# Attention and two expert layers: two-tensor steps on VectorE, mask copies on ScalarE, and the first sum of v on TensorE

**Profiler page.** How to read it: one execution, slowest core, us unless ns; L and a number is a source line. 1 busy time by engine, 2 the same in 40 slices (tenths; PEclk the granted TensorE clock), 3 DMA queues, 4 the chain that set the end, 5 groups by cost and what they waited for, 6 DMA issues and landing times.

```text
span 759.2 us, 15799 instructions
## 1 busy us (share of the span) xinstructions
PE 701.4 (92%) x4903; PEld 567.1 (75%) x4904; DVE 490.5 (65%) x960; ACT 342.2 (45%) x564; POOL 195.2 (26%) x263
## 2 busy tenths in 40 slices
PE   4778898799999999999999888999999999999993
PEld 2556666677887788887778676788888888888882
DVE  8889996796689887889888768213436314645110
ACT  4455766543446262646444330124446425555221
POOL 5767874101112112121211001011222221222111
PEclk9987999999999999999999999899999999999997
DMA  9773437787147545447544404314445614651100
GB/s 312 264 252 96 131 86 231 270 314 298 41 154 228 184 133 171 149 155 234 180 152 152 139 15 156 122 44 152 149 152 185 209 41 153 204 203 39 43 28 17
DMA packets 47016, 118.44 MB, mean 156 GB/s; under 512 B 6079, under 2 KB 6079, under 8 KB 46528
## 3 DMA queue, kind: packets, MB, share of 16 engines
q1 hardware_dynamic: 35984, 88.49, 34.9%
q0 software_dynamic: 7200, 22.55, 8.6%
q10 hardware_dynamic: 3792, 6.87, 2.4%
HBM read 100.84 MB, written 18.09 MB: 157 GB/s over the span
## 4 chain that ended last, share of the span: by engine, by line
PE 61%; DVE 19%; issue 9%; ACT 3%; DVEq 2%; POOL 2%; DMA 1%; ACTq 0%; POOLq 0%
PE psum L1243 16%; PE psum L1215 14%; PE psum L1221 8%; PE psum L1248 8%; DVE w_lo L808 4%; PE psum L1230 3%; DVE psum L966 3%; PE psum L1201 2%; PE psum L1144 1%; DVE l_now L966 1%; DMA staged<-in_moe_w 1%; DVE hid_lo L955 1%; PE psum L1064 1%; DVE x_lo L949 1%; PE psum L1178 1%
## 5 line engine op out<-in xcount | busy, mean ns | idle before, releaser
L808 DVE TENSOR_TENSOR w_lo<-staged,w_hi 128x1024 f32 (+1 forms) x128 | 148.1, 1219 | 25.8 <-issue 23.2
L1243 PE MATMUL psum<-w_hi,hid_hi 128*128 128x512 f32 x352 | 141.7, 402 | 4.5 <-ACT hid_hi L651 2.9
L955 DVE TENSOR_TENSOR hid_lo<-psum,hid_hi 128x1024 fp32r<-128x1024 f32 x44 | 53.7, 1220 | 140.6 <-ACT hid_hi L651 140.6
L1215 PE MATMUL psum<-w_hi,x_hi 128*128 128x512 f32 x352 | 142.5, 405 | 1.9 <-ACT x_hi L630 1.6
L1215 PE MATMUL psum<-w_lo,x_hi 128*128 128x512 f32 x352 | 139.9, 398 | 0.0
L1243 PE MATMUL psum<-w_lo,hid_hi 128*128 128x512 f32 x352 | 137.9, 392 | 0.0
L601 ACT ACTIVATE w_hi<-staged 128x1024 f32 (+1 forms) x128 | 125.5, 1049 | 8.2 <-DMA staged<-in_moe_w 5.7
L624 ACT ACTIVATE y_sb<-psum,gate_list 128x512 f32<-128x512 f32 x44 | 30.3, 690 | 201.4 <-PE psum L1248 198.3
L966 DVE CUSTOM_DVE_ANT_0 psum<-y_sb,wg 128x512 f32<-128x512 f32 x168 | 109.8, 724 | 0.0
L1221 PE MATMUL psum<-w_hi,x_lo 128*128 128x512 f32 x352 | 90.0, 398 | 3.4 <-DVE x_lo L949 3.4
L644 ACT ACTIVATE hid<-psum 128x1024 f32<-128x1024 f32 x44 | 45.2, 1028 | 102.0 <-PE psum L1221 101.3
(11 more groups left out here) (189 smaller groups left out, 879.8 us busy)
## 6 DMA issues: line engine op xcount, KB each, us to landing
staged<-in_moe_w SPq DMA_DIRECT2D x128, 512.0 KB, 5.4
y_rows<-y_sb POOLq DMA_DIRECT2D x22, 256.0 KB, 4.7
v_win<-in_v_windows SPq DMA_DIRECT2D x20, 256.0 KB, 2.8
kT<-in_k_cols SPq DMA_DIRECT2D x16, 296.0 KB, 6.7
qT<-in_q_cols SPq DMA_DIRECT2D x16, 288.0 KB, 7.5
x_rows<-x_out ACTq DMA_DIRECT2D x18, 256.0 KB, 3.4
staged<-in_v_alone SPq DMA_DIRECT2D x4, 640.0 KB, 5.5
staged<-in_v_both SPq DMA_DIRECT2D x4, 512.0 KB, 6.7
```

What stands on the lines that cost most here:

```text
L808: w.tensor_tensor(w_lo[:, at], staged[:, c * PIECE:(c + 1) * PIECE], w_hi[:, at].bitcast(F32), ALU.subtract).then_inc(lo_done[half], 1)
L955: w.tensor_tensor(lo, psum[:, 2:4, :], hi.bitcast(F32), ALU.subtract).then_inc(hT_lo, 1)
L1215: m.matmul(psum[:, c, :], x_hi[:, i, :], wt[:, o:o + 512], start=(i == 0 and wt is w_hi), stop=False)
L1243: m.matmul(psum[:, 5, :], hid_hi[:, i, :], wt[:, o:o + DM], start=(i == 0 and wt is w_hi), stop=False)
```

**Timings so far.**

- time, median of 3 runs: 763.08 us (762.79 to 764.11)
- the profiled execution: 760.9 us, span 759.2 us
- PE busy over the span: 701.4 us (92%)
- DVE busy: 490.5 us (65%)
- ACT busy: 342.2 us (45%)
- POOL busy: 195.2 us (26%)
- busy in 80 to 100 us: DVE 19.55, PE 16.83, POOL 16.87, ACT 13.07 us
- busy in 20 to 25 us: DVE 4.44, POOL 4.06, PE 2.45, ACT 0.89 us

**Task.**

```python
q_d = q.reshape(B, H, Sd, factor, D).mean(axis=3)      # factor = 4, Sd = 144
k_d = k.reshape(B, H, Sd, factor, D).mean(axis=3)
v_d = v.reshape(B, H, Sd, factor, D).mean(axis=3)
out_up = np.repeat(sm_attn(q_d, k_d, v_d), factor, axis=2)
mask = np.abs(pos[:, None] - pos[None, :]) < factor
scores = np.where(mask, scale * np.matmul(q, k.transpose(0, 1, 3, 2)), -1000000000.0)
out_local = np.matmul(softmax(scores), v)
x = out_up + out_local                                  # then to (2304, 512)
for e in range(E):                                      # and the same once more
    mask = e_idx == e
    h = np.maximum(x[mask] @ w1[e], 0.0)
    out[mask] = gate_w[mask, None] * eom[mask, e, None] * (h @ w2[e])
```

**Change tried.** The small steps of DVE on the maxima and sums of pooled units multiply by, or add, a tensor of constants instead of an immediate number. ACT makes the three copies of the mask, and DVE writes the edges of the mask in slot 2. In slot 3, PE sums v of the first sequence with eight products with the identity into two banks of PSUM, and DVE copies the sums from there. POOL no longer takes part in the first sum.

```diff
-        for b, slots in ((0, (3, 3, 3)), (1, (6, 6, 7, 7, 8, 8, 9)), (2, (12, 13, 14, 14, 15, 16, 17)),
+        for b, slots in ((0, (3,)), (1, (6, 6, 7, 7, 8, 8, 9)), (2, (12, 13, 14, 14, 15, 16, 17)),
...
+        minus_scale = sb_early("minus_scale", [HALF, 2, 2])
+        eps = sb_early("eps", [HALF, 2, 2])
...
+            act.wait_ge(band_done, 2)
+            a.activation(mask[KS:, 0, 0:KS], mask_hi[KS:, :], ACT.Copy).then_inc(mask_copied, 1)
+            act.wait_ge(mask_copied, 1)
+            a.activation(mask[:, 0, KS:], mask[:, 0, 0:KS], ACT.Copy).then_inc(mask_copied, 1)
+            act.wait_ge(mask_copied, 2)
+            a.activation(mask[:, 1:3, :], mask[:, 0, :].unsqueeze(1).to_broadcast([P, 2, 2 * KS]),
+                         ACT.Copy).then_inc(mask_copied, 1)
...
+            w.memset(minus_scale[:, :, :], -SCALE / FACTOR ** 2).then_inc(consts, 1)
+            w.memset(eps[:, :, :], EPS).then_inc(consts, 1)
...
-                dve.wait_ge(band_done, 2)
+            def mask_edges():
+                dve.wait_ge(mask_copied, 3)
                 lower, higher = slice(0, KS), slice(KS, P)
-                chain.link(w.tensor_copy(mask[higher, 0, 0:KS], mask_hi[higher, :]))
-                chain.link(w.tensor_copy(mask[:, 0, KS:], mask[:, 0, 0:KS]))
-                chain.link(w.tensor_copy(mask[:, 1:3, :], mask[:, 0, :].unsqueeze(1).to_broadcast([P, 2, 2 * KS])))
...
-            def sum_first_v():
-                dve.wait_ge(v4_in, 32)
+            def first_v_out():
                 dve.wait_ge(v_cleared, 1)
-                for f in (1, 2):
-                    chain.link(w.tensor_tensor(raw_both[:, 0, :], raw_both[:, 0, :], raw_both[:, f, :], ALU.add))
+                dve.wait_ge(v_first, 1)
+                w.tensor_copy(v_sum_alone[:, 0, :], psum[0:KEYS_ALONE, alone_bank, :]).then_inc(v_pooled, 1)
                 for s in range(2):
                     rows, cols = slice(s * KS, (s + 1) * KS), slice(s * D, (s + 1) * D)
-                    part = [raw_both[rows, f, :].rearrange("p (a d) -> p a d", a=HP) for f in (0, 3)]
-                    ins = w.tensor_tensor(v_sum_both[rows, 0, :, cols], part[0], part[1], ALU.add)
+                    ins = w.tensor_copy(v_sum_both[rows, 0, :, cols],
+                                        psum[rows, both_bank, 0:DM // 2].rearrange("p (a d) -> p a d", a=HP))
                 ins.then_inc(v_pooled, 1)
...
-                    w.tensor_scalar(top, top, -SCALE / FACTOR ** 2, None, ALU.mult).then_inc(s_read, 1)
+                    w.tensor_tensor(top, top, minus_scale[:, :, :], ALU.mult).then_inc(s_read, 1)
...
-                    chain.link(w.tensor_scalar(total, total, EPS, None, ALU.add))
+                    chain.link(w.tensor_tensor(total, total, eps[:, :, :], ALU.add))
...
+                if k == 2:
+                    mask_edges()
                 if k == 3:
-                    sum_first_v()
+                    first_v_out()
...
+            def sum_first_v():
+                pe.wait_ge(v4_in, 32)
+                for f in range(FACTOR):
+                    m.matmul(psum[0:KEYS_ALONE, alone_bank, :], ident[0:KEYS_ALONE, 0:KEYS_ALONE], raw_alone[:, f, :],
+                             start=(f == 0), stop=(f == FACTOR - 1))
+                for f in range(FACTOR):
+                    ins = m.matmul(psum[:, both_bank, 0:DM // 2], ident[:, :], raw_both[:, f, :],
+                                   start=(f == 0), stop=(f == FACTOR - 1))
+                ins.then_inc(v_first, 1)
...
                 if order.unit(k - TURN):
                     turn_probs(k - TURN)
+                if k == 3:
+                    sum_first_v()
```

More of the change, by code:

```diff
@@ L224, in attention_moe @@
         tr, ps_o, ps_x = 4, 5, 7
-        (consts, tok_table, wg_in, v4_in, pooled, v_part, v_pooled, v_cleared, selected, scored, s_read, shifted_in,
+        alone_bank, both_bank = 6, 7
+        (consts, tok_table, wg_in, v4_in, pooled, v_part, v_pooled, v_first, v_cleared, selected, mask_copied, scored, s_read, shifted_in,
          s_exp, s_inv, s_norm, bank_full, bank_read, pv, out_read, x_ev, x_tr, x_copy,
          l_mm, l_part, l_sum, l_copy, sum_made, wg_padded, cleared, counted, ident_done, band_done) = [sem(n) for n in (
-             "consts tok_table wg_in v4_in pooled v_part v_pooled v_cleared selected scored s_read shifted_in "
+             "consts tok_table wg_in v4_in pooled v_part v_pooled v_first v_cleared selected mask_copied scored s_read shifted_in "
              "s_exp s_inv s_norm bank_full bank_read pv out_read x_ev x_tr x_copy "
@@ L425, in sum_v @@
             def sum_v(b, step):
-                done = 5 * b - 3 if b else 0
+                done = 5 * (b - 1)
                 total = v_sum_alone[:, b % 2, :]
@@ L461, in _ @@
                 for b, step, _ in order.v_steps[k]:
-                    sum_v(b, step)
+                    if b:
+                        sum_v(b, step)
             for layer in range(2):
@@ L708, in tables @@
                 restart_at_tiles(TOK_TILES)
-                dve.wait_ge(band_done, 2)
+                for s in range(2):
+                    for rows in range(2):
+                        w.memset(select[rows * KS:(rows + 1) * KS, s:s + 1], float(rows == s)).then_inc(selected, 1)
+            def mask_edges():
+                dve.wait_ge(mask_copied, 3)
                 lower, higher = slice(0, KS), slice(KS, P)
-                chain.link(w.tensor_copy(mask[higher, 0, 0:KS], mask_hi[higher, :]))
-                chain.link(w.tensor_copy(mask[:, 0, KS:], mask[:, 0, 0:KS]))
-                chain.link(w.tensor_copy(mask[:, 1:3, :], mask[:, 0, :].unsqueeze(1).to_broadcast([P, 2, 2 * KS])))
                 first, last = slice(0, BAND), slice(S + BAND - (SUBS * UNITS_A_BATCH - 1) * QS, KS)
@@ L728, in pool_pair @@
                                 X_AXIS, ALU.add).then_inc(pooled, 1)
-            def sum_first_v():
-                dve.wait_ge(v4_in, 32)
+            def first_v_out():
                 dve.wait_ge(v_cleared, 1)
-                for f in (1, 2):
-                    chain.link(w.tensor_tensor(raw_both[:, 0, :], raw_both[:, 0, :], raw_both[:, f, :], ALU.add))
+                dve.wait_ge(v_first, 1)
+                w.tensor_copy(v_sum_alone[:, 0, :], psum[0:KEYS_ALONE, alone_bank, :]).then_inc(v_pooled, 1)
                 for s in range(2):
                     rows, cols = slice(s * KS, (s + 1) * KS), slice(s * D, (s + 1) * D)
-                    part = [raw_both[rows, f, :].rearrange("p (a d) -> p a d", a=HP) for f in (0, 3)]
-                    ins = w.tensor_tensor(v_sum_both[rows, 0, :, cols], part[0], part[1], ALU.add)
+                    ins = w.tensor_copy(v_sum_both[rows, 0, :, cols],
+                                        psum[rows, both_bank, 0:DM // 2].rearrange("p (a d) -> p a d", a=HP))
                 ins.then_inc(v_pooled, 1)
-                for s in range(2):
-                    for rows in range(2):
-                        w.memset(select[rows * KS:(rows + 1) * KS, s:s + 1], float(rows == s)).then_inc(selected, 1)
             def maxima(k):
@@ L782, in add_pooled @@
                                     [P, HP, n // FACTOR, FACTOR]), ALU.add).then_inc(out_read, 1)
-            dve.wait_ge(consts, 2 * RING)
+            dve.wait_ge(consts, 2 * RING + 2)
             w.memset(wg1[:, :, 2 * E:], 0.0).then_inc(wg_padded, 1)
```

**Effect.** Change in run time: +0.56%.

The changed kernel takes 766.88 us (median of 10 runs, 764.87 to 769.38), the kernel before 763.10 us (10 runs, 761.49 to 767.01). The ratio is 1.0056 with a 95% interval of 1.0039 to 1.0074: slower by 4.3 us or 0.56%. The profiled execution of the changed kernel has a span of 767.7 us against 759.2 us. That pair of traces is 8.5 us apart, more than the medians: the execution profiled before is among the short ones, the one profiled after the longest of its ten. So the traces are used for stretches, and the times for sums.

A forecast was written before the change was run, and what follows sets the result against it. Attention until about 104 us was taken as bound by DVE, PE close behind. Slow pace -7.5 + 4.5 = -3 us, fast about -11 us, weighted to the slow one -5.5 us: 757.5 us, range 750 to 763.

The forecast's parts named there:

- What PE's sum would cost: Slot 3 of attention: at half-speed products the first sum of v ends near 25 us, first product with v 4.5 us later.
- both paces: PE's sum of v in slot 3: about 10.5 us of products if PE runs slow, 5.3 us if fast.
- The two-tensor steps: DVE's small steps in attention: about 0.19 us each with two tensors, freeing 11 us of DVE, 7.5 us of it counted.
- The share of the freed time: Attention until about 104 us: of 11 us freed on DVE, 7.5 us gained, GpSimd taking some back.
- The mask copies: Start of attention: copies move from DVE to idle ScalarE, so the first pooling starts earlier, worth 1.5 us.
- The pace branch: PE's sum in slot 3 run fast: nothing lost, PE-bound slots behind it shorten, the kernel gains 11 us or so.
- The way to the end: From attention through routing: nearly all of the 5.5 us gain reaches the end, since the experts' work only starts earlier.

**Why the prediction was wrong.**

**The main cause.** The kernel became 4.3 us slower (ratio 1.0056, interval 1.0039 to 1.0074) because the first sum of v went to PE. PE needs 10.5 us for it, in the middle of the pipeline's first fill, when every engine waits for the result: DVE idles 9.78 us before its copies. The first product with v starts at 27.22 instead of 22.55 us. With that part undone the kernel took 761.8 us, within the uncertainty of the time before (0.9995, interval 0.9977 to 1.0013). With that part alone, on the kernel before, it took 767.85 us (1.0063, interval 1.0034 to 1.0091).

**What PE's sum would cost: right, in size too.** The prediction had both paces open, weighted the slow one, and for it had the sum at the slow pace from about 14.5 to near 25 us, 10.5 us of products, and the first product with v at about 27 us, 4.5 us later. Measured: 15.05 to 25.5 us and 27.22 us, 4.7 us later. The last slot of attention came 4.44 us late. A product of 512 columns took 1.71 us (6.84 us for four), where scaling a 144-column product of 0.57 us by its columns gives 2.0 us. That the sum came out at 10.5 us owes something to the guess that took fixed costs off the scaled 12.2 us.

**The two-tensor steps: the step that failed.** The prediction suspected GpSimd's tensor work behind the delay of DVE's small steps on the maxima and sums, and said that a two-tensor step "should not be delayed so"; it put the freed time at 11 us and its share in the total at 7.5 us, which alone turned a loss into a gain. The delay is real, but the two-tensor form with both tensors in SBUF has it just the same, and nothing was freed: the steps averaged 528 and 543 ns with an immediate number, 547 and 525 ns with a tensor. What it waits for can be read beside it. In the changed kernel DVE's and POOL's timelines show at 61.6 us:

```profile
61.69 1.23 DVE L765 TENSOR_TENSOR dmax<-dmax,minus_scale 72x4 f32<-72x4 f32 x1
```

```profile
61.64 1.27 POOL L439 TENSOR_TENSOR v_sum_alone<-v_sum_alone,staged 80x512 f32<-80x512 f32 x1
```

The step begins 0.05 us after an operation of POOL and ends with it, at 62.92 against 62.91 us. The same step took 0.157 us at its shortest. In this trace 17 of the 32 small steps began 0.15 us or more before the end of a tensor operation of POOL, and each of the 17 ended within 0.06 us of the end of one. DVE's large steps behave otherwise: the product of the scores in PSUM with the mask, a two-tensor step too, kept to 0.65 to 0.69 us in all 20 cases, most of them begun beside POOL. The worst case spans two operations of POOL:

```profile
86.16 2.08 DVE L780 TENSOR_TENSOR dsum<-dsum,eps 72x4 f32<-72x4 f32 x1
```

```profile
85.95 1.27 POOL L439 TENSOR_TENSOR v_sum_alone<-v_sum_alone,staged 80x512 f32<-80x512 f32 x1
87.18 1.04 POOL L416 TENSOR_TENSOR prob<-prob,row_max 128x512 f32<-128x512 f32 x1
```

It ends at 88.24 us, POOL's second operation at 88.22 us. When only the factors were moved to PSUM, so that the step read one input from SBUF, all sixteen took 153 to 155 ns beside the same POOL work, and the kernel went to 759.4 us, 2.4 us better than with the factors in SBUF (761.8 us; the first sum of v on DVE and POOL in both). So this two-tensor step of DVE waits out a POOL tensor operation when both inputs are in SBUF; with one in SBUF and one in PSUM it does not. The immediate form of before waited as well, although it reads a single tensor: the step of 1.24 us at 85.64 us ended at 86.88 us, POOL's addition beside it (85.58 us, 1.27 us) at 86.85 us. So the exchange swapped one exposed form for another, and the prediction's 7.5 us should have been zero. The Trainium skill, SBUF — State Buffer, section "SBUF: two separate sides", says that the pair of ports that the two engines share is an exclusive lock for the whole instruction, held by whichever starts first of a GpSimd operation and a DVE operation in a 2-port mode or with two SBUF inputs, in the latter case only against a GpSimd operation that reads SBUF. The traces agree, the 1.23 us beside the 1.27 us first of all.

The share of the freed time that was to reach the total was too high as well. Where the delay of the maxima steps did go, with their factors in PSUM, DVE spent 7.0 us less on the small steps, and the kernel gained 2.4 us, about a third; the prediction had two thirds (7.5 of 11 us). It took attention up to about 104 us for bound by DVE, with PE close behind, but in the trace before PE is busy without a break from 45 to 50 us and from 65 to 75 us, at half the clock, and DVE only 2.47 us of the first five.

The signs were in the trace before. DVE's own part of the first sum, a two-tensor step too, had taken 1378 ns on average for 64x256, in two instances from 18.51 to 21.28 us, while POOL added up v almost without a break (18.16 to 22.40 us):

```profile
L738 DVE TENSOR_TENSOR v_sum_both<-staged 64x256 f32<-64x256 f32 x2 | 2.8, 1378 | 0.0
```

Its copy of the same shape from PSUM took 416 ns in the changed kernel. With the 7.5 us at zero, the prediction's own 4.5 us of loss at the slow pace would have stood.

**The mask copies: right in kind, smaller in size.** The prediction counted 1.5 us from an earlier start of the pooling. It was 1.00 us at slot 0, because q then sets the start by its landing (DVE idles 1.12 us for it). Of that the last slot kept 0.84 us once the sum was given back. The times don't resolve it.

**The pace branch: right as a mechanism, wrong as a way to gain.** The prediction said that nothing would be lost if PE ran the sum at its fast pace, and put the gain then at 11 us, with 7.5 us for the small steps in it. With PE kept busy from 2.79 us on by 14 products whose results are not used, the sum did take 5.4 us, and its two traces had the last slot 2.1 and 2.7 us ahead of before (executions of 762.0 and 761.6 us). Yet the median of ten was 767.45 us, at a mean granted clock of 0.957 against 0.968 before. With the same idle products and no sum on PE it was 764.0 us at 0.953. More than half of the 0.015 by which the latter lies below the same kernel without idle products (0.968) comes from 15 to 35 us, where the kernel without them ran at the slow pace too and the column doesn't show it. In the two traces of the kernel with 0.957 there is no such part: the column reads 1.00 up to 35 us. By an estimate, 0.009 less than the changed kernel's 0.966 is 6.9 us of full pace over 767 us, against 6.6 us by which the last slot came earlier (2.12 us ahead of before instead of 4.44 us behind). So the lower clock would be enough to eat the gain. That it does is only argued: no trace of a long execution was taken, the idle products alone raised the time by no more than the intervals (0.13%), and the sum may have run slowly in the long executions. In the profiled execution of the changed kernel the sum ran at the slow pace from end to end.

**The way to the end.** "Nearly all should pass through to the end" held for the loss: 4.44 us at the last slot and 4.3 us in the times. In the changed kernel's trace there is a further 2 us between the last slot and routing, with a wait of 1.53 us for the store of an output buffer. The trace with the sum alone moved to PE has it too (1.58 us), the kernel before and the one with the sum given back don't. Of the two traces with idle products and the sum on PE, one has it (1.50 us) and one doesn't (0.33 us, for PE), and the kernel with idle products and the sum on DVE and POOL has it as well (1.68 us), so it isn't tied to the sum. It costs a lead: with idle products and the sum on PE the last slot was 2.12 us ahead of before, but routing opened 0.49 us behind (136.08 against 135.59 us). What brings it about was not found.

**What to carry to other kernels.**

Before a step is rewritten to escape a delay, look at how long steps of the new form take in the same stretch of the old trace: the two engines' timelines side by side show by equal ends who waits for whom. Count where the inputs lie, and not only how many there are: beside GpSimd's tensor work a small two-tensor step was free with one of its inputs in PSUM, and held with both in SBUF; the form with an immediate number, with a single input from SBUF, was held too. Work moved to an engine that is "free" costs its full length when it lands where the pipeline fills and everything waits for its result. And PE, which had been waiting in between, did it at half its pace (1.71 against about 0.9 us for a product of 512 columns).

**What the runs showed of the hardware.**

- A 72x4 step of DVE on two tensors took up to 2.08 us beside GpSimd with both in SBUF, and with one of them in PSUM never over 0.155 us. With an immediate number and its one tensor in SBUF it took up to 1.97 us.
- In the changed kernel PE was busy without a break from 13.14 us on and was fast only at 25.44 us; with idle products from 2.79 us on it was fast at 8.76 us. These two paces differ by a factor of 1.9 (3.66 against 7.05 us for the same four products), close to that of its levels, 1.2 and 2.4 GHz.
- The column of the granted clock reads 1.00 for the whole sum, while its products take 1.71 us, twice what they take at the fast pace. In the first tens of microseconds the durations have to be read, not that column. Later the two agree: 0.50 from 36 us on, with the slow durations.
- The Trainium skill, TensorE: Matmul & The Clock Gate, "Seeing it yourself", warns that the clock events in a trace are not to be trusted one by one; this case's first 25 us agree, by the 1.00 beside 1.71 us.
- A mean of the granted clock can differ by what the column leaves out: with 14 early products of no use it was 0.953, without them 0.968 (the sum on DVE and POOL in both). Of that difference 0.009 comes from 15 to 35 us, though from about 21 to 31 us both ran their products at the same slow pace.
